# One attention, mixture-of-experts and feed-forward kernel: the later pairs' queries and keys prepared in six units instead of eight

**Profile.** One profiled execution on the slowest core, in us unless ns is written; L12 is line 12 of the kernel. 1 busy time (PEld: TensorE's weight loads), 2 busy tenths in 40 slices (PEclk: granted clock), 3 DMA queues, 4 the chain that ended last, 5 costly groups with the idle time before them and its releaser, 6 DMA issues.

```text
span 932.9 us, 13476 instructions
## 1 busy us (share of the span) xinstructions
PE 891.1 (96%) x4984; PEld 776.9 (83%) x4984; DVE 394.2 (42%) x751; ACT 414.6 (44%) x698; POOL 307.7 (33%) x208
## 2 busy tenths in 40 slices
PE   7999999999998799999999999997999999999997
PEld 6667666667656799999999999997989899998996
DVE  6877776776855622222222222222233333333222
ACT  5767667666665034334343443422443322333222
POOL 3201100000600145685555746589653200100100
PEclk9999999999999799999999999999999999999999
DMA  6772473364303123856646544453432110000000
GB/s 161 176 173 67 111 176 90 86 153 105 116 13 113 37 83 125 261 162 213 201 173 225 168 139 152 149 172 117 139 128 69 40 40 22 34 0 0 35 1 34
DMA packets 69269, 103.97 MB, mean 111 GB/s; under 512 B 33269, under 2 KB 35317, under 8 KB 69205
## 3 DMA queue, kind: packets, MB, share of 16 engines
q1 hardware_dynamic: 54112, 72.75, 26.7%
q0 software_dynamic: 5488, 15.51, 5.2%
q10 hardware_dynamic: 9604, 14.88, 4.8%
HBM read 64.61 MB, written 20.81 MB: 92 GB/s over the span
## 4 chain that ended last, share of the span: by engine, by line
PE 85%; DVE 8%; issue 3%; ACT 3%; POOL 1%; DMA 0%; ACTq 0%; POOLq 0%; DVEq 0%
PE psS L889 15%; PE psS L1028 15%; PE psS L1043 10%; PE psS L907 7%; PE psV L764 7%; PE psS L737 5%; PE psV L1043 5%; PE psT L750 5%; PE psV L907 4%; PE psM L907 4%; DVE W L1102 3%; PE psM L721 2%; PE psT L922 1%; DVE neg_max L1108 1%; ACT probT L1432 1%
## 5 line engine op out<-in xcount | busy, mean ns | idle before, releaser
L539 POOL TENSOR_TENSOR W<-staged,W 128x1024 fp32r<-128x1024 f32 x80 | 191.4, 2395 | 130.8 <-ACT W L1499 112.4
L889 PE MATMUL psS<-xT_hi,W 128*128 128x416 f32 x512 | 142.3, 359 | 1.1 <-DVE xT_lo L1305 1.1
L1028 PE MATMUL psS<-x2T_hi,W 128*128 (+1 forms) x512 | 134.2, 344 | 1.6 <-ACT x2T_hi L1567 1.6
L1423 ACT ACTIVATE prob<-psS,exp_arg 128x768 f32<-128x768 f32 x96 | 95.5, 994 | 27.7 <-DVE exp_arg L1111 27.5
L1108 DVE TENSOR_REDUCE neg_max<-psS 128x1 f32<-128x768 f32 x96 | 91.5, 953 | 36.1 <-PE psS L737 35.3
L1311 DVE SCALAR_TENSOR_TENSOR hT_lo<-psS,hT_hi 128x416 fp32r<-128x416 f32 x64 | 37.9, 592 | 156.8 <-ACT hT_hi L1492 156.8
L1432 ACT ACTIVATE probT<-psT 128x768 f32<-128x768 f32 x96 | 78.0, 812 | 55.4 <-PE psT L750 53.8
L1028 PEld LDWEIGHTS psS<-x2T_hi,W 128*128 128x128 f32 x512 | 94.5, 191 | 7.0 <-ACT x2T_hi L1567 2.0
L737 PE MATMUL psS<-W 128*128 128x384 f32 x384 | 91.2, 360 | 4.4 <-ACT prob L1423 3.6
L534 POOL TENSOR_TENSOR W<-staged,ones_col 128x1024 fp32r<-128x1024 f32 x13 | 24.6, 1895 | 214.4 <-PE psS L737 132.8
L1379 DVE TENSOR_TENSOR g_sb<-psS,sig 128x384 f32<-128x384 f32 x64 | 35.7, 558 | 140.5 <-ACT sig L1573 140.5
(11 more groups left out here) (262 smaller groups left out, 1405.5 us busy)
## 6 DMA issues: line engine op xcount, KB each, us to landing
staged<-in_moe_w SPq DMA_DIRECT2D x64, 512.0 KB, 3.6
ys_dram<-x_sb ACTq DMA_DIRECT2D x68, 208.0 KB
W<-q_hi SPq DMA_DIRECT2D x30, 192.0 KB, 3.6
W<-k_hi SPq DMA_DIRECT2D x30, 192.0 KB, 3.8
staged<-in_moe_w_in SPq DMA_DIRECT2D x8, 512.0 KB, 3.5
staged<-in_moe_w_out SPq DMA_DIRECT2D x8, 512.0 KB, 3.6
v_raw<-in_v SPq DMA_DIRECT2D x8, 384.0 KB, 4.4
x_dram<-x_sb SPq DMA_DIRECT2D x2, 1536.0 KB, 7.0
```

Source lines behind the costliest of these rows:

```text
L539: nc.gpsimd.tensor_tensor(W[:, at + BLOCK:at + BLOCK + CH], staged[:, n % 2], W[:, at:at + CH].bitcast(F32), ALU.subtract).then_inc(s_spli ...
L889: mm = nc.tensor.matmul(psS[:, 0, f % 2, 0:TM], W[:, at:at + P], x[:, t % 2, c], start=c == 0 and n == 0, stop=c == DC - 1 and n == 2)
L1028: mm = nc.tensor.matmul(psS[:, 0, f % 2, 0:GN], W[:, at:at + P], x[:, bass.ds(buf + c * GN, GN)], start=c == 0 and n == 0, stop=c == DC - ...
L1423: nc.scalar.activation(prob[:, o, :].rearrange("p (a c) -> p a c", a=2), psS[:, o, :, 0:HALF], ACT.Exp, bias=exp_arg[:, o, 0:1], scale=exp ...
```

**Timings so far.**

- time, median of 3 runs: 935.34 us (934.54 to 935.37)
- span of the profiled execution: 932.9 us
- time of the profiled execution: not given apart from its span; the three timed runs are above
- mean granted TensorE clock: 0.989
- PE busy: 891.1 us (96%)
- PEld busy: 776.9 us (83%)
- ACT busy: 414.6 us (44%)
- DVE busy: 394.2 us (42%)
- POOL busy: 307.7 us (33%)
- chain that ended last: PE 85%, DVE 8%, issue 3%, ACT 3%, POOL 1%

**Reference program.**

```python
# q, k, v: [2, 8, 768, 64] f32; proj: [64, 6]
q_bits = (einsum('bhsd,dk->bhsk', q, proj) > 0)
k_bits = (einsum('bhsd,dk->bhsk', k, proj) > 0)
q_bucket = sum(q_bits * 2 ** arange(6)); k_bucket = sum(k_bits * 2 ** arange(6))
mask = q_bucket[:, :, :, None] == k_bucket[:, :, None, :]
scores = where(mask, matmul(q, k.T) / 8, -1e9)
attn = softmax(scores)
out = matmul(attn, v)        # then the experts and the feed-forward layer
```

**Change tried.** For pairs 1 to 7 the eight units become six. ACT copies the transposed q or k in full fp32 into a new tile, `turned`. GpSimd makes the high and the low part from it. The hash is one fp32 matmul for each half of the sequence, with weights of 64 columns, the two halves in the two column halves of the PE array. DVE makes all bits of one side in one operation, into `hash_s`, and SyncE moves them into W by four small DMAs a side. GpSimd prepares the wide weights and thresholds at the start, and four chunks of expert weights that it split at the start are now split one after each of pairs 1 to 4. The first pair is prepared as before (its functions are renamed to `first_unit`, and lines that only follow from new counts are left out here).

```diff
@@ -26,6 +26,9 @@
     PAIRS = HEADS // 2
     STEPS = HEADS * NT
     UNITS = 8
+    LATER_UNITS = 6
+    UNIT_STEPS = {0: 0, 1: 1, 2: 2, 4: 3, 5: 4, 6: 5}
+    FIRST_STEPS = {1: 0, 2: 1, 3: 2, 4: 3, 5: 4, 6: 5}
...
             thrQ, thrK, sclQ, sclK = (thr[:, i:i + 1] for i in range(4))
+            turned = tmp(c, "turned", [P, S])
+            hash_w = tmp(c, "hash_w", [P, 2, D])
+            hash_s = tmp(c, "hash_s", [P, 2, HALF])
+            thr_w = tmp(c, "thr_w", [P, 4])
...
-        def unit_bank(u, first):
-
-            return (psS[:, 0, 0], psS[:, 0, 1], psS[:, 1, 0], psS[:, 1, 1], psT[:, 0], psT[:, 1], psV, psM)[u] if first else psM
+        def unit_bank(u):
+
+            return (psS[:, 0, 0], psS[:, 0, 1], psS[:, 1, 0], psS[:, 1, 1], psT[:, 0], psT[:, 1], psV, psM)[u]
+
+        def units_done(pr, u):
+
+            return (UNITS + LATER_UNITS * (pr - 1) if pr else 0) + u
+
+        def drained(pr, u):
+
+            return (UNITS + 2 * (pr - 1) if pr else 0) + u
 
         def moved(pr):
 
             return max(96 * pr - 48, 0)
+
+        def hashes_moved(pr):
+
+            return max(64 * (pr - 1), 0)
 
         def columns(t, buf, j):
...
 
-            return n // PS + 1, n % PS - (n < PS)
+            return n // PS + 1, (FIRST_STEPS if n < PS else UNIT_STEPS).get(n % PS, -1)
 
...
@@ -412,9 +437,8 @@
         def _(sp):
             def load_qk(pr):
                 src = 2 * pr
-                for raw, view, s, u in ((q_raw, q_v, s_q, 2), (k_raw, k_v, s_k, 4)):
-                    if pr:
-                        sp.wait_ge(s_unit, UNITS * (pr - 1) + u)
+                for raw, view, s, u in ((q_raw, q_v, s_q, 2), (k_raw, k_v, s_k, 4 if pr == 1 else 5)):
+                    sp.wait_ge(s_unit, units_done(pr - 1, u))
                     for hh in range(2):
                         sp.dma_start(raw[:, :, hh], view[src + hh].rearrange("p (t d) -> p t d", d=D)).then_inc(s, 16)
@@ -422,6 +446,18 @@
                 if pr >= 2:
                     sp.wait_ge(s_AV, 2 * CHUNKS * (pr - 1))
                 sp.dma_start(v_raw[:, pr % 2], v_v[2 * pr:2 * pr + 2].rearrange("h p n -> p h n")).then_inc(s_v[pr % 2], 16)
+
+            def move_hashes(pr):
+
+                if pr == 1:
+                    sp.wait_ge(s_wide, 4)
+                for side, which, s in ((0, QB, s_hq), (1, KB, s_hk)):
+                    sp.wait_ge(s_ud, drained(pr, side + 1))
+                    for hh in range(2):
+                        for half in range(2):
+                            at = half * D + hh * 32
+                            sp.dma_start(stack(2 * (pr % 2) + hh, which)[D:D + 2 * bits, half * HALF:(half + 1) * HALF].bitcast(F32),
+                                         hash_s[at:at + 2 * bits, side]).then_inc(s, 16)
 
             def stage_chunk(block, c):
@@ -458,7 +494,10 @@
                 if pr >= 2:
                     sp.wait_ge(s_S, PS * (pr - 1))
                 for hi, lo, s, u in ((q_hi, q_lo, s_stq, 2), (k_hi, k_lo, s_stk, 4)):
-                    sp.wait_ge(s_ud, UNITS * pr + u)
+                    if pr:
+                        sp.wait_ge(s_qklo, 4 * (pr - 1) + u)
+                    else:
+                        sp.wait_ge(s_ud, u)
                     for hh in range(0 if pr else 1, 2):
                         rows, slot = slice(hh * D, (hh + 1) * D), 2 * (pr % 2) + hh
@@ -474,6 +513,7 @@
                     load_qk(pr + 1)
                 if pr:
                     load_v(pr)
+                    move_hashes(pr)
                 if pr < 6:
                     stage_chunk(0, pr)
...
             pool.wait_ge(s_first, 6)
-            for c in range(4):
-                split_chunk(0, c)
+            for slot in (2, 3):
+                for which in (QB, KB):
+                    nc.gpsimd.memset(stack(slot, which)[D:P].bitcast(F32), 0.0).then_inc(s_wide, 1)
+            pool.wait_ge(s_wide, 4)
+            nc.gpsimd.memset(hash_w[:], 0.0).then_inc(s_wide, 1)
+            nc.gpsimd.memset(thr_w[:, 0:2], 0.0).then_inc(s_wide, 1)
+            nc.gpsimd.memset(thr_w[:, 2:3], -MASK).then_inc(s_wide, 1)
+            nc.gpsimd.memset(thr_w[:, 3:4], 1.0).then_inc(s_wide, 1)
+            pool.wait_ge(s_proj, 32)
+            pool.wait_ge(s_sign, 4)
+            for n in range(4):
+                pool.wait_ge(s_wide, 8 + 2 * n)
+                rows = slice(32 * n, 32 * (n + 1))
+                for side, base, step in ((0, bits - 1, -1), (1, -bits, 1)):
+                    nc.gpsimd.affine_select(out=thr_w[rows, side:side + 1], in_=thr_w[rows, side:side + 1], compare_op=ALU.is_ge,
+                                            fill=-FLT_MIN, base=base, pattern=[[0, 1]], channel_multiplier=step).then_inc(s_wide, 1)
+            for hh in range(2):
+                pool.wait_ge(s_wide, 16 + 2 * hh)
+                rows = slice(hh * D, (hh + 1) * D)
+                for side in range(2):
+                    nc.gpsimd.tensor_tensor(hash_w[rows, side, hh * 32:hh * 32 + 2 * bits].rearrange("p (n b) -> p n b", n=2),
+                                            proj_sb[rows, None, :].to_broadcast([D, 2, bits]),
+                                            sign[rows, side, :, None].to_broadcast([D, 2, bits]), ALU.mult).then_inc(s_wide, 1)
+
+            pool.wait_ge(s_wide, 20)
+
+            def round_half(pr, i):
+
+                c = slice(i % 2 * HALF, (i % 2 + 1) * HALF)
+                hi, lo = ((q_hi, q_lo), (k_hi, k_lo))[i // 2]
+                n = 4 * (pr - 1) + i + 1
+                pool.wait_ge(s_hi, 4 * pr + i + 1)
+                if i in (0, 2):
+                    pool.wait_ge((s_stq, s_stk)[i // 2], moved(pr))
+                nc.gpsimd.tensor_tensor(hi[:, c], turned[:, c], ones_col[:].to_broadcast([P, HALF]), ALU.mult).then_inc(s_qkhi, 1)
+                pool.wait_ge(s_qkhi, n)
+                nc.gpsimd.tensor_tensor(lo[:, c], turned[:, c], hi[:, c].bitcast(F32), ALU.subtract).then_inc(s_qklo, 1)
+
+            for pr in range(1, PAIRS):
+                for i in range(4):
+                    round_half(pr, i)
+                if pr <= 4:
+                    split_chunk(0, pr - 1)
             pool.wait_ge(s_S, PS * (PAIRS - 1))
             for c in range(4, 8):
...
         def _(pe):
-            def unit(pr, u, first=False):
+            def unit(pr, u):
+
+                side, part = divmod(u, 3)
+                if part == 0:
+                    pe.wait_ge((s_q, s_k)[side], 32 * (pr + 1))
+                    pe.wait_ge(s_ud, drained(pr, side))
+                else:
+                    pe.wait_ge(s_hi, 4 * pr + 2 * side + part)
+                if part < 2:
+                    raw = (q_raw, k_raw)[side]
+                    for j in range(NT // 2):
+                        last = nc.tensor.transpose(psM[:, j * P:(j + 1) * P],
+                                                   raw[:, part * (NT // 2) + j].rearrange("p h d -> p (h d)"), ident[:])
+                else:
+                    if pr == 1:
+                        pe.wait_ge(s_wide, 20)
+                    for half in range(2):
+                        last = nc.tensor.matmul(psM[half * D:(half + 1) * D, 0:HALF], hash_w[:, side],
+                                                turned[:, half * HALF:(half + 1) * HALF], start=True, stop=True)
+                last.then_inc(s_unit, 1)
...
@@ -728,7 +827,9 @@
                     pe.wait_ge(s_thr, 4)
                     pe.wait_ge(s_first, 6)
                 elif n == NT or n % PS == 0:
-                    pe.wait_ge(s_ud, UNITS * (n // PS + 1))
+                    pe.wait_ge(s_ud, drained(n // PS + 1, 0))
+                    at_least(pe, s_hq, hashes_moved(n // PS + 1))
+                    at_least(pe, s_hk, hashes_moved(n // PS + 1))
                     pe.wait_ge(s_stq, moved(n // PS + 1))
                     pe.wait_ge(s_stk, moved(n // PS + 1))
                 at_least(pe, s_exp, n - 1)
...
 
-            def unit(pr, u, first=False, heads=(0, 1)):
-                ps = unit_bank(u, first)
+            def unit(pr, side):
+
+                dve.wait_ge(s_unit, units_done(pr, 3 * side + 3))
+                at_least(dve, (s_hq, s_hk)[side], hashes_moved(pr))
+                nc.vector.tensor_scalar(hash_s[:, side], psM[:, 0:HALF], thr_w[:, side:side + 1], thr_w[:, 2 + side:3 + side],
+                                        ALU.is_gt, ALU.mult).then_inc(s_ud, 1)
...
@@ -1148,8 +1254,8 @@
                     normalise(hd - 2)
                 if n:
                     pr, u = unit_at(n - 1)
-                    if pr < PAIRS and 0 <= u < UNITS:
-                        unit(pr, u)
+                    if pr < PAIRS and u in (2, 5):
+                        unit(pr, u // 3)
                 if n + 2 < STEPS:
                     statistics(n + 2)
...
         def _(act):
-            def unit(pr, u, first=False):
+            def unit(pr, u):
+
+                side, half = divmod(u, 3)
```

(65 more changed lines are left out.)

**Effect.** New time over old: 1.0499, so slower.

| | before | after |
|---|---|---|
| time, median | 935.17 us (934.54 to 935.37) | 981.84 us (978.32 to 982.86) |
| ratio, 95% interval | 1 | 1.0499 (1.0482 to 1.0516) |
| span of the profiled execution | 932.9 us | 979.7 us |
| mean granted TensorE clock | 0.989 | 0.960 |
| PE busy | 891.1 us (96%) | 895.1 us (91%) |

The change makes the kernel 46.7 us slower. DVE has 40 us less to do and POOL 56 us more; each is busy for 37% of the span at most. PE is as busy as before, but in a span 47 us longer.

The account below looks back on a forecast made before the run. The prediction took the attention stage to be bound by PE working in program order. From 935 us it took 13 us of saved hash work and added 35 us of PE idling for late hash moves: 957 us, range 933 to 978.

Parts of the forecast that it names:

- the direction: Whole kernel: slower than 935 us, at 957 us; chance 0.80 of slower by over 0.2%, 0.15 of faster by over 0.2%.
- The mechanism: SyncE's queue: hash moves come behind moves and loads, landing after about 19 us; first scores due after about 11.8 us.
- the size of the gap in the sum: PE before each next pair's first scores: idle 5.5 us for six pairs, 1.5 us for the last, 35 us in all.
- The lower clock: PE after the gaps: a lower clock would add some more time; no size given.
- The saving: PE's hash units in attention: 3.6 us a pair today, about 1.8 us a pair saved, 13 us over seven pairs.
- The way to a faster kernel: SyncE's queue: if small moves and loads hold it so briefly that hashes land before due, only the saving remains, 922 us.

**Why the prediction had the direction right and the size too small.**

The changed kernel is slower by 46.7 us (935.17 to 981.84) because the eight small DMAs that carry a pair's hash bits stand last in SyncE's queue, behind q's and k's moves and the next pair's loads; PE stands idle for them seven times, 51.9 us in all, and works on at a lower clock after each. With only these eight moves issued from GpSimd's queue the kernel took 918.6 us; with them left on SyncE's queue but put ahead of the loads, 947.0 us; with them left out, 917.3 us.

The time adds up from the intervals between weighted sums, one in every second step (us; the columns are the kernel before, with weighted sums from 112.09 to 145.89 us; the changed kernel, from 93.37 to 133.31 us; and it with the moves on GpSimd's queue, from 75.01 to 106.17 us):

| two steps with | before | changed | moves by GpSimd |
|---|---|---|---|
| q's transposes | 5.42 | 5.34 | 5.33 |
| k's transposes before, q's hash after | 5.42 | 5.36 | 5.34 |
| q's hash before, k's transposes after | 5.79 | 5.16 | 5.16 |
| k's hash | 7.48 | 5.64 | 5.64 |
| no unit | 4.83 | 4.83 | 4.83 |
| the next pair's first scores | 4.86 | 13.61 | 4.86 |
| a pair | 33.80 | 39.94 | 31.16 |

The seven intervals with a gap are 63.9 us longer in all than seven of 4.85 us: 51.9 us of idle PE and 12.0 us of work at the lower clock behind the gaps. The rest of the change saves 17.6 us. 63.9 - 17.6 = 46.3 us, and 46.7 us were measured. All of it lies in the attention: its last weighted sum starts 46.7 us later than in the kernel before (277.81 to 324.49 us), and what follows takes 655 us of the profiled span in both.

Point by point:

- **The mechanism was right.** The prediction said that the hash moves come last in SyncE's queue, that the first scores are due about 11.8 us after k's last transposes, and that about 19 us pass until the hashes have landed, so that PE idles. Measured, PE runs dry 11.9 us after the transposes (109.30 to 121.22 us) and the scores start after 19.2 us (128.47 us).
- **The step that failed is the size of the gap in the sum.** The prediction's own addition of queue times gave 19 us against 11.8, so 7 us; the sum then used 5.5 us for six pairs and 1.5 us for the last, on the thought that small moves might be cheaper than 0.64 us. They were dearer: a move of 12 rows holds SyncE's queue for 0.78 us, as long as one of 64 rows. The ordinary gaps were 7.0 to 7.3 us and the last 4.4 us.
- **Two gaps were longer, which the prediction treated as the others.** In pair 0's steps no weighted sum stands yet in the first six, so PE comes to the next pair's scores sooner: 7.2 us after k's first move is issued (31.67 to 38.88 us) and not 8.8 us (112.42 to 121.22 us). The queue also took 0.6 us longer there, and the gap was 9.5 us. In front of pair 5's hash moves the v load held the queue for 3.05 us, not 0.78; the gap was 9.4 us. Why that load took so long no run shows. Together, gaps of 51.9 us stand where 35 us were forecast.
- **The lower clock was named and left out of the sum.** From the first scores behind a gap to the next weighted sum it took 4.7 to 5.4 us, at granted clocks down to 0.50, and 35.4 us over the seven gaps. With PE kept at work in the gap by small added matmuls, five of the seven stretches ran at full clock and took 3.36 us each. Seven of 3.36 us are 23.5 us, so the clock cost 12 us, 1.3 to 2.0 us a gap.
- **The saving was undersized, 13 us for 17.6 us.** The prediction took the steps with q's and k's hash units down to 5.58 and 5.88 us (4.83 us without a unit, 0.75 us for each new one, 0.3 us for turning back a head) and left the steps with transposes as they were, 1.8 us less for a pair. They took 5.34 and 5.64 us, and the steps with transposes became shorter too (5.42 to 5.33 us for q's, 5.42 to 5.16 us for k's), 2.6 us a pair. Why the transposes' steps became shorter no run shows. That the larger part of the saving hangs on DVE, two runs of the kernel before suggest: with half of DVE's threshold operations left out for pairs 2 to 7 it took 923.6 us, 11 us less; with a third of the hash matmuls left out, 932.2 us, 2.4 us less. In the changed kernel one threshold operation a side of 0.67 us stands for four of 0.68 us.
- **The miss of 25 us (957 to 981.8) is these three terms:** 17 us of gaps and 12 us of lower clock more than in the sum, and 4.6 us of saving more.
- **The way to a faster kernel was rightly put:** if the hashes land before they are due, only the saving is left. With the queue's order changed so that they nearly do (924.6 us), or with the moves on another queue (918.6 us), that is what came out.

**What to carry to other kernels.**

Count the issues in a DMA queue's program order, not the bytes: what comes last in it leaves after the sum of all the issue times before it, so put what the next stage waits for ahead of prefetches, or in a queue that is idle. Compare the time at which the last of them leaves with the time at which the waiting engine runs dry, and use the sum as the rows give it; a doubt about one price belongs in the range, not in the middle of the forecast. Where PE will stand idle for 7 us, add what it does behind the gap at the lower clock, here 1.3 to 2.0 us a time; and when an engine frees the bank that PE waits for, count its saving too: here half of that engine's operations were worth 11 us, and a third of the matmuls 2.4 us.

**What the hardware showed that I had not expected.**

- In the changed kernel's timeline around its third gap, a DMA of 12 rows and 18 KB held SyncE's queue for 0.78 us (6.22 us for eight), no less than one of 64 rows and 192 KB (0.46 to 0.80 us). Four of the same small DMAs held GpSimd's queue for 2.09 us, 0.52 us each.
- The granted clock was 0.50 for the 4 us after a gap of 7.3 us, and it was 1.00 where identity matmuls had filled 6.1 us of a 7.9 us gap. Half the clock cost 1.5 us of those 4 us; at full clock PE waited 0.30 us for ACT there.
- Gaps of nearly the same length ended at either level of the clock. With the hash moves ahead of the loads, the granted clock in the 2.6 us behind gaps of 3.09 and 3.04 us was 0.50 and 0.54, and behind gaps of 2.89, 3.74 and 3.10 us it was 1.00.
- The seven gaps ended with the same kind of DMA, but the view of waits puts five of them down to "issue".
